# Reordering TensorE's products and VectorE's low parts in a pipelined attention stage, and storing the last output rows one by one

**Profiler page.** How to read it: one execution, slowest core, us unless ns; L and a number is a source line. 1 busy time by engine, 2 the same in 40 slices (tenths; PEclk the granted TensorE clock), 3 DMA queues, 4 the chain that set the end, 5 groups by cost and what they waited for, 6 DMA issues and landing times. The chain is left out here.

```text
span 1048.9 us, 19167 instructions
## 1 busy us (share of the span) xinstructions
PE 1023.4 (98%) x6054; PEld 951.5 (91%) x6054; DVE 628.9 (60%) x1325; ACT 599.6 (57%) x1342; POOL 526.8 (50%) x502
## 2 busy tenths in 40 slices
PE   7999999998999999999989999999999999999998
PEld 5888888887999999999989999999999988888886
DVE  6888888888986455444988786755322342222221
ACT  5888888897655344443566656666554742323331
POOL 7777878888577675865932330372441830000000
PEclk9999999999899999999989999999999999999999
DMA  6322332220213434445547757324534554344442
GB/s 174 72 53 55 69 70 47 59 48 1 71 54 130 146 127 147 155 143 196 182 153 220 224 169 204 115 106 161 176 131 162 187 177 127 98 128 128 127 124 65
DMA packets 146982, 130.55 MB, mean 124 GB/s; under 512 B 68961, under 2 KB 142433, under 8 KB 146785
## 3 DMA queue, kind: packets, MB, share of 16 engines
q1 hardware_dynamic: 140128, 121.55, 38.3%
q10 hardware_dynamic: 6784, 8.13, 2.3%
HBM read 80.88 MB, written 48.76 MB: 124 GB/s over the span
## 5 line engine op out<-in xcount | busy, mean ns | idle before, releaser
L675 PE MATMUL psum<-xop,wop 128*128 128x384 f32 x840 | 282.4, 336 | 2.4 <-ACT u L1603 1.1
L676 PE MATMUL psum<-xop,wop 128*128 128x384 f32 x840 | 281.6, 335 | 0.0
L677 PE MATMUL psum<-xop,wop 128*128 128x384 f32 x840 | 281.6, 335 | 0.0
L675 PEld LDWEIGHTS psum<-xop,wop 128*128 128x128 f32 x840 | 158.5, 189 | 4.2 <-issue 2.0
L676 PEld LDWEIGHTS psum<-xop,wop 128*128 128x128 f32 x840 | 158.5, 189 | 0.0
L677 PEld LDWEIGHTS psum<-xop,wop 128*128 128x128 f32 x840 | 158.4, 189 | 0.0
L1172 DVE TENSOR_TENSOR hh<-hs,hh 128x384 fp32r<-128x384 f32 x96 | 57.3, 600 | 140.3 <-ACT hh L1568 140.3
L1824 POOL TENSOR_TENSOR wop<-wst,wop 128x512 fp32r<-128x512 f32 x60 | 84.9, 1431 | 85.1 <-ACT wop L1454 85.1
L1568 ACT CAST hh<-hs 128x384 fp32r<-128x384 f32 x96 | 49.1, 513 | 124.9 <-PE psum L677 119.8
L675 PE MATMUL psum<-wo,hh 128*128 128x512 f32 x288 | 112.1, 389 | 0.8 <-DVE hh L1172 0.8
L676 PE MATMUL psum<-wo,hh 128*128 128x512 f32 x288 | 112.1, 389 | 0.0
(11 more groups left out here) (165 smaller groups left out, 2230.1 us busy)
## 6 DMA issues: line engine op xcount, KB each, us to landing
hid<-v_ring SPq DMA_DIRECT2D x216, 192.0 KB, 2.0
hs<-hid SPq DMA_DIRECT2D x180, 192.0 KB, 2.4
hs_more<-hid SPq DMA_DIRECT2D x42, 192.0 KB, 2.7
wst<-in_moe_w_in_dram SPq DMA_DIRECT2D x20, 256.0 KB, 3.7
out_dram<-yo ACTq DMA_DIRECT2D x18, 256.0 KB, 3.1
q_in<-in_q_dram SPq DMA_DIRECT2D x32, 128.0 KB, 2.4
v_in<-in_v_dram SPq DMA_DIRECT2D x32, 128.0 KB, 2.3
wo_raw<-in_moe_w_out_dram SPq DMA_DIRECT2D x16, 256.0 KB, 3.3
```

The costliest lines, as they stand in the source:

```text
L675: nc.tensor.matmul(dst, ah, bh, start=start, stop=False, skip_group_check=True)
L676: nc.tensor.matmul(dst, ah, bl, start=False, stop=False, skip_group_check=True)
L677: return nc.tensor.matmul(dst, al, bh, start=False, stop=stop, skip_group_check=True)
```

**Starting point.**

| | kernel before |
|---|---|
| median of 3 runs | 1050.94 us |
| profiled execution: its time / its span | 1050.93 us / 1048.9 us |
| PE busy | 1023.4 us (98%) |
| PEld busy | 951.5 us (91%) |
| DVE busy | 628.9 us (60%) |
| ACT busy | 599.6 us (57%) |
| POOL busy | 526.8 us (50%) |
| 125 to 185 us: PE / PEld / DVE / ACT / POOL busy of 60 us | 59.29 / 51.72 / 53.25 / 51.68 / 48.76 |
| granted TensorE clock, 125 to 185 us | 1.00 |

**Task.**

```python
scores = where(causal, -1e9, q @ k.T / sqrt(D)); a = softmax(scores)
local = a @ v
q_p = phi(q)                                  # phi(x) = max(x, 0) + exp(min(x, 0))
mem_out = (q_p @ M_prev) / (q_p . z_prev + 1e-6)
x = sigmoid(beta) * mem_out + (1 - sigmoid(beta)) * local
x = (silu(x @ w_gate) * (x @ w_val)) @ moe_w_out        # 512 -> 1536 -> 512
h = x @ w_in;  out = (h * sigmoid(1.702 * h)) @ w_out   # 512 -> 2048 -> 512
```

**Patch.** On TensorE the memory's product goes from ahead of the scores of row tile 3 to just ahead of the first value product; the transpositions of the feature map (`tr_phi`) go from ahead of value products 3 to behind them, to the transpositions of probability group 0; `last_scores` of the next pair goes from the start of that pair to ahead of value products 4. On DVE the low part of the feature map is made after unit 0's maximum in the next pair, low part 5 ahead of unit 6's maximum, and low part 6 ahead of unit 7's maximum. On ACT the high part of group 0 goes ahead of the feature map's. At the very end the last three output tiles are copied and stored each as soon as its own product is done, the middle one by DVE and SP, the others by ACT.

```diff
--- before.py
+++ after.py
@@ -265,6 +265,8 @@
         hh_lo = sem("hh_lo")
         f_done = sem("f_done")
         o_read = sem("o_read")
+        o_last = sem("o_last")
+        o_middle = sem("o_middle")
         y_out = [sem(f"y_out{i}") for i in range(2)]
@@ -636,6 +638,8 @@
                         load_hid(m)
             for m in range(2 * HS_RING, B2_TILES):
                 load_hid(m)
+            sp.wait_ge(o_middle, 1)
+            sp.dma_start(out[HB * 5 + P:HB * 5 + 2 * P, :], yo[:, 1, 1]).then_inc(y_out[1], 16)
             for i in range(2):
                 sp.wait_ge(y_out[i], 3 * 3 * 16)
@@ -788,14 +792,14 @@
                     tr_phi(m)
                     pe.wait_ge(maxed, UNITS)
                     prob_transposes(m, par, 0)
+                    last_scores(m + 1, old)
                     return
-                last_scores(m, par)
                 prob_transposes(n, old, 1)
                 prob_transposes(n, old, 2)
-                memory_part(n)
                 tile_scores(m, par, 3)
                 if not final:
                     tr_q(m + 1, old)
+                memory_part(n)
                 value_part(n, 0, 0)
                 prob_transposes(n, old, 3)
                 prob_transposes(n, old, 4)
@@ -811,10 +815,12 @@
                 value_part(n, 1, 1)
                 value_part(n, 0, 2)
                 value_part(n, 1, 2)
-                tr_phi(m)
                 value_part(n, 0, 3)
                 value_part(n, 1, 3)
+                tr_phi(m)
                 prob_transposes(m, par, 0)
+                if not final:
+                    last_scores(m + 1, old)
                 value_part(n, 0, 4)
                 value_part(n, 1, 4)
@@ -962,7 +968,10 @@
                     last = three(psum[:, bank * BANK:(bank + 1) * BANK],
                                  hh[:, m % HS_RING, 0, col], hh[:, m % HS_RING, 1, col],
                                  w[:, 0], w[:, 1], f == 0, f == F2 - 1)
-                last.then_inc(f_done, 1)
+                    if (c, f) == (5, F2 - 1):
+                        last.then_inc(o_last, 1)
+                if (c, f) != (5, F2 - 1):
+                    last.then_inc(f_done, 1)
             pe.wait_ge(g_step, 1)
             zeros(10)
@@ -1106,6 +1115,8 @@
                         lo_p(n, which)
                 max_unit(m, par, 0)
+                if not first:
+                    lo_phi(n)
                 lo(1)
                 lo(2)
                 make_norm(m, 0)
@@ -1123,22 +1134,21 @@
                 row_scale(m, 0, 1)
                 max_unit(m, par, 5)
                 row_scale(m, 1, 0)
+                lo(5)
+                row_scale(m, 1, 1)
                 max_unit(m, par, 6)
-                row_scale(m, 1, 1)
-                lo(5)
                 if not final:
                     lo_k(m + 1, 1 - par)
+                lo(6)
                 max_unit(m, par, 7)
                 row_scale(m, 2, 0)
                 max_unit(m, par, 8)
                 row_scale(m, 2, 1)
-                lo(6)
                 for step in range(2):
                     row_scale(m, 3, step)
                 if not final:
                     make_phi(m + 1, 1 - par)
                 lo_p(m, 0)
-                lo_phi(m)
             dve.wait_ge(masks_made, 2)
             for h in range(2):
                 r = slice(h * D, (h + 1) * D)
@@ -1153,6 +1163,7 @@
                 pair(2 * i + 1, 1)
                 pair(2 * i + 2, 0)
             pair(PAIRS - 1, 1, final=True)
+            lo_phi(PAIRS - 1)
             def x_lo_op(e, n):
@@ -1380,6 +1391,9 @@
                 combine(n)
             for m in range(HS_RING, B2_TILES):
                 hh_lo_op(m)
+            dve.wait_ge(y_out[1], 48 * 2)
+            dve.wait_ge(o_last, 2)
+            nc.vector.tensor_copy(yo[:, 1, 1], psum[:, 6 * BANK:7 * BANK]).then_inc(o_middle, 1)
         @block.scalar
@@ -1486,8 +1500,8 @@
                 hi_m(m, par)
                 if not final:
                     exp_q(m + 1, old)
+                hi_p(m, 0)
                 hi_phi(m)
-                hi_p(m, 0)
                 if final:
                     act.wait_ge(o_done, m)
                     hi_v(m, par)
@@ -1690,6 +1704,17 @@
                     act.wait_ge(o_read, 3 * c + t + 1)
                     act.dma_start(out[token:token + P, :], yo[:, c % 2, t]
                                   ).then_inc(y_out[c % 2], 16)
+
+            def read_last():
+
+                act.wait_ge(y_out[1], 48 * 2)
+                for t in (0, 2):
+                    act.wait_ge(o_last, t + 1)
+                    nc.scalar.copy(yo[:, 1, t], psum[:, (5 + t) * BANK:(6 + t) * BANK]
+                                   ).then_inc(o_read, 1)
+                    token = HB * 5 + P * t
+                    act.wait_ge(o_read, 3 * 5 + t // 2 + 1)
+                    act.dma_start(out[token:token + P, :], yo[:, 1, t]).then_inc(y_out[1], 16)
             hi_p(PAIRS - 1, 1)
             hi_p(PAIRS - 1, 2)
@@ -1728,7 +1753,7 @@
                     wo_hi_op(14 + m)
                 if m and m % F2 == 0:
                     read_out(m // F2 - 1)
-            read_out(B2_TILES // F2 - 1)
+            read_last()
         @block.gpsimd
```

**Predicted.** The prediction took TensorE to set the attention stage's pace, with two short waits per pair for VectorE's low parts. It summed 1050.94 + 8.2 (15 pairs at 0.55) - 1.1 (end) = 1058.0 us, range 1043 to 1066 us.

**Effect.** The kernel now needs 1.7% more time.

The changed kernel takes 1068.64 us (median of 4 runs, 1066.35 to 1069.51) against 1050.53 us: 18.1 us more, a ratio of 1.0168, 95% interval 1.0152 to 1.0184. The forecast was 1058 us, with a range up to 1066 us. Its direction was right, and the size was too small.

A forecast was written before the change was run, and what follows sets the result against it.

The forecast's parts named there:

- The two moves that the prediction priced at 8.2 us: Attention stage: low parts sooner and transpositions behind value product 3, net price 0.55 us per pair over 15 pairs.
- Low part 5 sooner makes low part 6 no sooner: VectorE, ScalarE: unit 6's maximum starts 0.67 us later, delaying high part 6; value product 3 starts no sooner than about 234.9.
- The gain of 1.1 us at the end: End of the kernel: two output copies (1.07 us) leave the path.
- The move of the memory's product only reorders work where I see no such wait to fill: TensorE, attention stage: moving the memory's product fills no visible wait; no cost or gain was given.
- [T]he sooner scores of unit 0 do not shorten this chain: Attention stage: sooner scores do not shorten the chain from low part 5 to value product 3; no time was given.
- The strongest rival in the prediction: Attention stage: VectorE and ScalarE run ahead, both value-product waits go, about 0.4 us per pair; about 1044 us; faster: chance 0.32.

**Why the prediction had the direction right and the size wrong.**

The main cause of the 18.1 us more: pieces of TensorE's work that filled waits, or that others waited for, were moved, and the prediction priced one such move and put two at nothing. Putting moves back divides the 18.1 us (each difference of two kernels is known to 2 to 4 us). The two moves that the prediction priced at 8.2 us, the low parts sooner and the feature map's transpositions behind value products 3, cost 5.7: with the last scores alone put back the kernel is 9.2 us over, and with these two put back as well 3.5. The last scores ahead of value products 4, for which the prediction had nothing, cost the other 8.9. The 3.5 that are left, with the gain at the end in them, belong to the memory's product, the feature map's later low part and the order of two high parts; with the first two of these put back too, 1.5 are left. Added alone to the kernel that is 3.5 us over, the transpositions cost 8.6 us, the low parts 5.4 and the last scores 5.1: more in sum than the 14.6 that the three cost together.

- Low part 5 sooner makes low part 6 no sooner, since unit 6's maximum, exponential and high part come later: right as a chain. Value product 3 starts 3.28 or 3.76 us after unit 5's maximum, against 3.76 in the middle pairs of the kernel before, and waits 0.51 or 0.97 us. With both low parts put back the kernel took 1070.85 us, no gain. With unit 6's maximum alone put back ahead of low part 5, and low part 6 left sooner, it took 1058.85 us, and the wait of value product 3 went: the gain of one low part and the loss by the other had cancelled.
- The transpositions then stand behind value product 3 instead of in its wait, at 0.61 us a pair, 8.2 us net: right in mechanism. Added to a kernel with the low parts and the last scores in their old places, this move cost 8.6 us, with 0.60 us of idle time in every pair; together with the sooner low parts, as the prediction had it, 5.7.
- The gain of 1.1 us at the end: right, 1.2 us from the last weight load to the end of the span. It was hidden in the total.
- "The move of the memory's product only reorders work where I see no such wait to fill": wrong. That product ran while VectorE took unit 0's maximum, for which tile 3's scores wait. With the three larger moves undone and this one kept, the scores' weight load is held up by 0.38 us and a pair takes 15.45 us; with the product and the feature map's low part put back too, that wait is gone and a pair takes 15.25 us. In time this step is 2.0 us, not much more than its uncertainty, and the two were put back together, so that only the wait is the product's for certain.
- "[T]he sooner scores of unit 0 do not shorten this chain": this is the step that failed, for the prediction took from it that they cost nothing. They lengthened another chain that was not followed at all. The scores of about 1.0 us stand ahead of the value products 4 that complete a pair's output. ScalarE copies that output, and now waits 0.5 to 0.6 us for it; in its queue behind the copy stand the high parts 1 and 2, so VectorE starts low parts 1 and 2 later: 2.2 us after the transpositions of groups 1 and 2 begin, instead of 1.3 us in the kernel before and 1.7 with these scores alone put back. Tile 2's scores wait for the maxima that follow, 0.27 us in the middle pairs. With these scores alone put back the kernel took 1059.96 us, and both waits went: where VectorE's row sum took 0.6 us a middle pair went from 16.44 to 15.96 us, and where it took 0.16 from 15.95 to 15.66. About 3 us of the 8.9 lie in the last two pairs, which went from 17.42 and 17.43 us to 15.68 and 16.15, and those are not of this chain alone. Tile 2's scores waited 1.33 and 1.42 us there, behind an operation of the norm that takes over 1.0 us instead of 0.2 beside GpSimd; with all three larger moves put back they still wait 0.78 and 1.36 us. Whether that operation meets GpSimd hangs on 0.2 us of start time, so this part is chance as much as cause.

The strongest rival in the prediction, that sooner maxima would let VectorE and ScalarE run ahead so that both waits of value products go, did not happen: unit 0's maximum came sooner by 0.5 us in the pair (0.0 us instead of 0.5 after the transpositions of groups 1 and 2 begin), but VectorE then had to wait for ScalarE's high parts 1 and 2.

The costs don't simply add. With the last scores and the transpositions put back and the low parts sooner, the pair is still at 15.92 us, through a loop of VectorE and ScalarE; the low parts cost 8.9 - 3.5 = 5.4 us there, and nothing measurable beside both other moves (18.1 us over with them, 19.4 without). With the transpositions put back and the low parts sooner, the last scores cost nothing: 8.9 us over with them and without. Undoing one move says what it costs beside the rest, not what it costs by itself.

**What to carry to other kernels.**

Before work is moved in an in-order queue, ask two things of the place it leaves: which wait it was filling (here 0.6 us of transpositions and 0.97 us of the memory's product, with hardly any idle time in the records of before), and who waits for what it is moved ahead of, through to the queues behind the waiter. A short idle time in front of an instruction says little of how long its wait would be without the work that stands before it. When several moves are made at once, try them in combinations, since moves that each hold a pair at 15.5 to 16 us hide one another.

**What was not expected of the hardware.**

A tiny VectorE operation can take as long as a GpSimd instruction. In the changed kernel the row sum's operation on 128x2 elements ahead of low part 5, beside GpSimd's scaling of the probabilities, took 0.15 or 0.16 us in the middle pairs where value product 3 waited 0.51 us, and 0.62 to 0.64 us in those where it waited 0.97: these 0.5 us are the difference between the two steps of 15.95 and 16.44 us. (In the kernel before it took 0.60 us in every middle pair.) The norm's, on 128x10, took 0.16 to 0.22 us and, beside two GpSimd subtractions that ran from 240.14 to 242.66 us, 1.24 us: it started at 241.45 and ended at 242.69, with the second of them (242.66). The Trainium skill, "SBUF — State Buffer", section "SBUF: two separate sides", says that a VectorE operation with two SBUF inputs and a GpSimd operation that reads SBUF share a port pair by an exclusive lock, and that the first to start holds it for its whole instruction. The trace agrees: the operation begun 0.03 us behind a subtraction took 1.27 us, and the one begun 0.15 us ahead took 0.21 us. The records do not place the start to better than 0.1 us: in the changed kernel a row sum begun 0.06 us behind a scaling (164.79 and 164.73 us) took 0.16 us, and one begun 0.08 us behind (213.65 and 213.57 us) 0.63, to the scaling's end. So a shift of 0.2 us in a queue cost 1 us here.
